# Thirteen held weight pieces instead of nine, and a last phase with its products in another order

### What is the reference?

```python
# 1. attention in windows: each chunk of 32 queries sees 8 memory keys and 56 keys around it, 8 heads of 64
# 2. x = attention output [3072, 512]
h = x @ w_in                                  # [3072, 2048]
g = (a0 + a1*h + a2*h**2 + a3*h**3) / (1 + |b0|*|h| + |b1|*h**2 + 1e-6)
x = g @ w_out                                 # [3072, 512]
# 3. soft mixture of 8 experts with 4 slots each (32 slots)
logits = x @ phi                              # [3072, 32]
d = softmax(logits, over the tokens)
slot_input = d.T @ x                          # [32, 512]
for e in range(8):
    h = relu(slot_input[e] @ w1[e])           # w1[e]: [512, 1024]
    slot_out[e] = h @ w2[e]                   # w2[e]: [1024, 512]
c = softmax(logits, over the slots)
out = c @ slot_out                            # [3072, 512]
```

### Which lines change?

- `dynamic_dma_scratch_size` goes from its default to 1024 bytes, and `part` and `dT` no longer have buffers: both lie over the columns of `cst` that held `phi`. The copy into `part` on ScalarE waits for the transpose of the `dT` of the tile before.
- `early` grows from 9216 to 13312 columns, `EARLY` from 9 to 13 pieces; the four more are read in steps 6 to 8 of the pipeline, two in a step.
- On TensorE, stage 8 stands before the turns of the second group; the row product (`slot_rows(0)`) stands in the middle of stage 13 and not before it; the first half of the combine, one block before, is cut in three: after stage 13, after stage 14, and in the middle of stage 15. The second half of the combine uses seven accumulator banks and not five.

```diff
-        early = sb("early", [P, 9216])
+        early = sb("early", [P, 13312])
...
-        part = sb("part", [P, P])
-        dT = sb("dT", [P, P])
...
+        part = dT = cst[:, 2 * P:2 * P + KD * NS]
...
-        EARLY, ATT, WF, LATE, LEFT_G, TMP = 9, 3, 16, 2, 2, 3
+        EARLY, ATT, WF, LATE, LEFT_G, TMP = 13, 3, 16, 2, 2, 3
...
-        o_bank = [at[:, 0, :], at[:, 1, :], gb[:, :], at[:, 2, :], sl[:, :]]
+        o_bank = [at[:, 0, :], at[:, 1, :], gb[:, :], at[:, 2, :], sl[:, :], hb[:, 0, :], hb[:, 1, :]]
+        o_banks = (5, 7)
...
-                if n < 7:
+                if n < 9:
                     for i in range(2 * (n - 2), min(2 * n - 2, EARLY)):
                         load_quarter(i // 4, i % 4)
...
-            def expert_out(stage):
+            def expert_out(stage, js=range(4)):
...
-                pe.wait_ge(stage_ready[stage], 64)
-                for j in range(4):
+                if js[0] == 0:
+                    pe.wait_ge(stage_ready[stage], 64)
+                for j in js:
...
-                i.then_inc(stage_used, 1)
+                if js[-1] == 3:
+                    i.then_inc(stage_used, 1)
...
-            def combine(ch):
+            def combine(ch, a):
                 cs = slice(HC * ch, HC * ch + HC)
-                pe.wait_ge(s_kept, ch + 1)
-                if ch == 0:
+                if a == 0:
+                    pe.wait_ge(s_kept, ch + 1)
+                if ch == 0 and a == 0:
                     pe.wait_ge(hT_act, 2)
                     pe.wait_ge(cT_act, 1)
                     pe.wait_ge(cT_dve, 1)
-                nb = len(o_bank)
-                for a in range(PAIRS // 4):
...
+                nb = o_banks[ch]
...
             expert_hidden(1, 2)
             expert_hidden(1, 3)
+            expert_out(8)
             expert_turns(1)
-            for stage in range(8, 13):
+            for stage in range(9, 13):
                 expert_out(stage)
+            expert_out(13, (0, 1))
             slot_rows(0)
-            expert_out(13)
-            combine(0)
+            expert_out(13, (2, 3))
+            combine(0, 0)
             expert_out(14)
-            expert_out(15)
+            combine(0, 1)
+            expert_out(15, (0, 1))
+            combine(0, 2)
+            expert_out(15, (2, 3))
             slot_rows(1)
-            combine(1)
+            for a in range(PAIRS // 4):
+                combine(1, a)
...
                 act.wait_ge(lg_psum, n + 1)
                 need(act, lT_psum, n)
+                need(act, dk_psum, n)
                 A(part[:, :], l_bank(n)[:, 0:P], ACT.Copy).then_inc(part_sb, 1)
...
-                    A(o_out(ch, j), o_bank[j % len(o_bank)], ACT.Copy).then_inc(o_act, 1)
+                    A(o_out(ch, j), o_bank[j % o_banks[ch]], ACT.Copy).then_inc(o_act, 1)
...
-                    V.tensor_copy(o_out(ch, j), o_bank[j % len(o_bank)]).then_inc(o_dve, 1)
+                    V.tensor_copy(o_out(ch, j), o_bank[j % o_banks[ch]]).then_inc(o_dve, 1)
...
-    nc = _bacc.Bacc("TRN2", target_bir_lowering=False, num_devices=1)
+    nc = _bacc.Bacc("TRN2", target_bir_lowering=False, num_devices=1, dynamic_dma_scratch_size=1024)
```

More of the change, by code:

```diff
@@ L649, in combine @@
                     pe.wait_ge(cT_dve, 1)
-                nb = len(o_bank)
-                for a in range(PAIRS // 4):
[L652 to L664, removed]
+                nb = o_banks[ch]
+                for m in range(2):
+                    for r in range(4):
+                        j = 4 * a + r
+                        q = PAIRS * ch + (j - nb if j >= nb else -1)
+                        if m == 0 and q >= 0:
+                            pe.wait_ge((o_dve, o_act)[q % 2], q // 2 + 1)
+                        if m == 0 and q >= 1:
+                            pe.wait_ge((o_act, o_dve)[q % 2], (q + 1) // 2)
+                        rows = slice(NS * r, NS * r + NS)
+                        i = mm(o_bank[j % nb][:, HC * m:HC * m + HC], cT[rows, 2 * a + m, :], s_rows[rows, cs],
+                               start=True, stop=True)
+                        if m == 1:
+                            i.then_inc(o_psums, 1)
             for kd in range(KD):
```

### What does the profiler show before the change?

One profiled execution on the slowest core, in us unless ns is written; L12 is line 12 of the kernel. 1 busy time (PEld: TensorE's weight loads), 2 busy tenths in 40 slices (PEclk: granted clock), 3 DMA queues, 4 the chain that ended last, 5 costly groups with the idle time before them and its releaser, 6 DMA issues.

```text
span 522.9 us, 15793 instructions
## 1 busy us (share of the span) xinstructions
PE 505.4 (97%) x6568; PEld 380.8 (73%) x6568; DVE 439.8 (84%) x821; ACT 399.3 (76%) x776; POOL 0.2 (0%) x4
## 2 busy tenths in 40 slices
PE   7899999999999999999999999999999999999984
PEld 7667777877787787778777777877787787643442
DVE  5898999999999999999999999999999999751132
ACT  1878989888988988898888889888988988821122
POOL 0000000000000000000000000000000000000000
PEclk9999999999999999999999999999999999999998
DMA  8982275345113221312221231322113125999998
GB/s 338 419 347 102 84 263 199 119 172 182 43 62 104 60 85 62 104 43 72 92 81 65 61 105 44 96 68 79 68 61 103 47 79 207 414 408 410 409 404 363
DMA packets 23398, 85.29 MB, mean 163 GB/s; under 512 B 2592, under 2 KB 2720, under 8 KB 21408
## 3 DMA queue, kind: packets, MB, share of 16 engines
q1 hardware_dynamic: 23184, 84.09, 43.9%
q10 hardware_dynamic: 144, 0.20, 0.1%
HBM read 77.99 MB, written 6.29 MB: 161 GB/s over the span
## 4 chain that ended last, share of the span: by engine, by line
PE 90%; DMA 4%; ACT 2%; DVE 1%; SPq 1%; issue 1%; DVEq 0%; ACTq 0%
PE hb L407 18%; PE hb L409 17%; PE hb L408 17%; PE gb L337 9%; PE sl L454 4%; PE at L337 4%; PE mb L431 4%; PE at L384 3%; PE at L360 3%; DMA place<-w 2%; DMA g<-w_in 2%; PE at L597 1%; PE hb L597 1%; PE mb L439 1%; PE hb L343 1%; SPq L256 1%
## 5 line engine op out<-in xcount | busy, mean ns | idle before, releaser
L407 PE MATMUL hb<-w_hi,x_hi 128*128 128x512 f32 x384 | 162.8, 424 | 1.6 <-DVE x_lo L924 1.6
L409 PE MATMUL hb<-w_hi,x_lo 128*128 128x512 f32 x384 | 152.0, 396 | 0.0
L408 PE MATMUL hb<-w_lo,x_hi 128*128 128x512 f32 x384 | 151.5, 394 | 0.0
L716 ACT ACTIVATE hs<-hb 128x512 f32<-128x512 f32 x96 | 57.1, 595 | 48.3 <-PE hb L409 47.0
L409 PEld LDWEIGHTS hb<-w_hi,x_lo 128*128 128x128 f32 x384 | 72.3, 188 | 17.7
L407 PEld LDWEIGHTS hb<-w_hi,x_hi 128*128 128x128 f32 x384 | 72.3, 188 | 15.9 <-issue 2.0
L408 PEld LDWEIGHTS hb<-w_lo,x_hi 128*128 128x128 f32 x384 | 72.6, 189 | 11.8
L933 DVE SCALAR_TENSOR_TENSOR h<-h,few,ab 128x512 f32<-128x512 f32 x96 | 71.8, 748 | 10.6 <-ACT h L720 10.4
L938 DVE SCALAR_TENSOR_TENSOR tt<-tt,cst,hs 128x512 f32<-128x512 f32 x96 | 72.2, 752 | 3.4
L725 ACT ACTIVATE h<-h,few 128x512 f32<-128x512 f32 x96 | 70.2, 731 | 5.8 <-DVE h L933 4.4
L948 DVE SCALAR_TENSOR_TENSOR g<-tt,cst,h 128x512 f32<-128x512 f32 x96 | 71.5, 746 | 2.3 <-ACT h L729 0.2
(11 more groups left out here) (150 smaller groups left out, 539.8 us busy)
## 6 DMA issues: line engine op xcount, KB each, us to landing
place<-w SPq DMA_DIRECT2D x60, 512.0 KB, 9.3
v_in<-v_windows SPq DMA_DIRECT2D x24, 520.0 KB, 3.6
kw<-k_windows SPq DMA_DIRECT2D x24, 512.0 KB, 4.4
qT<-q_t SPq DMA_DIRECT2D x24, 256.0 KB, 2.8
wout<-w_out_t SPq DMA_DIRECT2D x4, 1024.0 KB, 15.2
wout<-w_out SPq DMA_DIRECT2D x4, 1024.0 KB, 7.8
g<-w_in SPq DMA_DIRECT2D x3, 1024.0 KB, 10.7
out_dram<-o_c SPq DMA_DIRECT2D x6, 512.0 KB, 4.6
```

The lines of the kernel that those rows point to most:

```text
L407: mm(o, x_hi[:, p, xs], w_hi[:, f, kd, :], start=kd == 0, stop=False)
L408: mm(o, x_hi[:, p, xs], w_lo[:, f, kd, :], start=False, stop=False)
L409: i = mm(o, x_lo[:, p, xs], w_hi[:, f, kd, :], start=False, stop=kd == KD - 1)
```

### How fast was the old version?

| | |
|---|---|
| time, median of 3 runs | 524.55 us (524.44 to 525.28) |
| the profiled execution's own time | 524.7 us |
| its span in the profile | 522.9 us |
| TensorE busy | 505.4 us (97%) |
| VectorE busy | 439.8 us (84%) |
| ScalarE busy | 399.3 us (76%) |
| read from HBM, written | 77.99 MB, 6.29 MB |
| mean rate of the transfers | 161 GB/s over the span |

### What was expected?

Behind 440 us a full transfer stream, a count of bytes at some 409 GB/s, was taken to set the end: 524.55 - 5.1 for four pieces + 0.3 for a gap = 519.7 us, range 518.8 to 521.5 us.

### Faster or slower?

| | before | after |
|---|---|---|
| time, median of 4 runs | 524.87 us (524.44 to 525.28) | 520.58 us (520.38 to 521.12) |
| span of the profiled execution | 522.9 us | 518.8 us |
| TensorE busy | 505.4 us | 504.5 us |
| read from HBM, written | 77.99 MB, 6.29 MB | the same |

The account below looks back on a forecast made before the run.

Parts of the forecast that it names:

- The stream before 440 us has room, and places come free in time, so the stream stays full.: Pipeline: DMA engines have room for the four pieces; places free in the same order; stream should stay full, 5.1 us less.
- The extra wait before `part` costs some 0.3 us of TensorE and nothing of the stream.: Before `part`: the extra wait costs some 0.3 us of TensorE, not of the stream.
- A smaller scratch might hold fewer transfers outstanding and slow them.: Strongest opposing way: fewer outstanding transfers, rate 10% lower over 80 us, costs 8 us, giving 527.5 us; slower 0.03.
- TensorE keeps up, since eight stages, turns, row product and combine end near 505 us.: From w2 start at about 485.3 us, 1.8 us a stage: TensorE keeps up with data coming 5.1 us earlier.
- the sum: Whole kernel: 524.55 - 5.1 + 0.3 for a gap = 519.7 us.
- A gap of 0.3 us, up to 0.5, where the loads end.: Loads' end, 502.5 us: first stores ready just about then; gap of half a microsecond possible, 0.3 in the sum.
- The new order as a help that only starts the stores early.: Combine starting after stage 13 makes first stores ready about when loads end, at 502.5 us.
- The seven banks and the earlier stage 8 bring nothing that is seen.: Seven accumulator banks and earlier stage 8: nothing that can be seen in the time.

### Why was the prediction right, and which term was off?

The main cause of the gain is the number of bytes behind 440 us. In the kernel before, the DMA engines were busy there without a break, at some 409 GB/s, up to the end. Four pieces of 512 KB that are read earlier take 2.10 MB out of that stream, 5.1 us. The change took 520.58 us against 524.87 us: 4.3 us came out, and that much only because the new order on TensorE brings the last stores forward too. With half of the products of three stages left out as well, the kernel took 519.53 us against 524.68 us: then the 5.1 us came out whole.

- *The stream before 440 us has room, and places come free in time, so the stream stays full.* Right up to 500 us: with the change the share of time in which the DMA engines were busy was 1.03 (what the view shows when they are full) from 480 to 500 us, and TensorE's waits at the end of the pipeline did not grow by more than the extra wait ahead of `part`.
- *The extra wait before `part` costs some 0.3 us of TensorE and nothing of the stream.* Right in kind, and smaller: the slot products behind it began at 458.21 us and not at 458.04 us.
- *A smaller scratch might hold fewer transfers outstanding and slow them.* It did not: nine pieces with the small scratch and the new order took 524.42 us against 524.68 us, and its transfers ran at 408 to 409 GB/s from 440 to 500 us. The Trainium skill says in "SBUF — State Buffer", section "SBUF size: 192, 224, or 256?", that the 16 KiB of descriptor scratch hold the descriptors of transfers that GpSimd issues. The trace agrees as far as it goes: every piece and every store here is issued by SyncE.
- *TensorE keeps up, since eight stages, turns, row product and combine end near 505 us.* Right on the time: it ended stage 15 at 505.2 us, without one wait for a piece. But this is where the sum was off. The prediction compared the *last* eviction of the second half of the output columns, near 512 us, with the stream's end at 518 us and found six microseconds to spare. What counts is the *first* store of that half. It was issued at 509.2 us, and behind it stand six stores of 0.52 MB, 7.7 us at that rate. The 1.9 us that are left to the span, 518.8 us, are the start of the first store and the end of the last; in four other kernels that were run they were 1.8 to 2.2 us. This first store had moved by 3.2 us, not by 5.1.
- *A gap of 0.3 us, up to 0.5, where the loads end.* The mis-sized term: with the change the DMA engines run short twice, by 0.6 us at 500 to 504 us, ahead of and between the first half's stores, and by 1.0 us at 508 to 510 us, ahead of the second half's. The kernel before had lost 0.24 us in this way, and about 1.0 us in all is missing from the gain: the last piece landed 4.3 us earlier and not 5.1, and the span is 4.1 us shorter. With half of the products of three stages left out the first hole closed and the second shrank (share 0.84 in place of 0.54), and the time fell by 1.05 us, so TensorE's chain made the greater part of them. With 1.0 us in place of 0.3 the sum gives 520.45 us, and 520.58 us were measured.
- *The new order as a help that only starts the stores early.* It is worth far more together with the pieces than alone. The order alone took 524.42 us (0.3 us less than before), the pieces alone 522.81 us (1.9 us less), both together 4.3 us less. The order alone may be worth up to 0.6 us more than that, since TensorE's granted clock fell to 0.54 to 0.61 of full speed over 4 us in that kernel and its stream had a hole of 0.6 us. With the old order and the four more pieces the whole first combine stands before stages 14 and 15 and waits for its evictions (5.7 us in one block, against 3.3 us in three parts), the second half's first store comes at 511.5 us, and the DMA engines stand still for almost 2 us ahead of it.
- *The seven banks and the earlier stage 8 bring nothing that is seen.* Not tested apart, nor were the cuts in the combine and the place of the row product. TensorE began the stages on `w2` at 485.4 us and not at 487.1 us, and after the change its chain is one that sets the end, so the reason given for this (that only bytes count) no longer holds there.

### What carries over to other kernels?

Where the transfer stream is full to the last instruction, bytes moved out of that stretch are worth their number divided by the rate, until the chain that feeds the stores becomes the later one. So for the last phase two ends should be worked out: the bytes behind a point, and the *first* store of the last block plus everything that stands behind it. A reordering that gives nothing by itself can be what lets the other half of a change pay: here 0.3 and 1.9 us alone, 4.3 us together. The second end, as bytes behind that store divided by the rate and some 2 us more, met the span of five of the six kernels with the small scratch to 0.2 us; in the sixth, whose last packets trickled, it fell 0.6 us short.

### What did the runs show of the hardware that was not expected?

- With the new order and nine pieces TensorE waited 2.0 us for a piece and was busy for 2.02 of 4 us. Then the granted clock was 0.61 and 0.54 of full speed in two windows, so for most of them at the lower level of 1.2 GHz, while it was busy without a break (windows, columns as above):

```profile
494.00:496.00 2.00, 1.30 (x25) 0.52 (x16) 0.12 (x1) 0.00 (x0) 0.00 (x0) 1.00 1.05 414
496.00:498.00 2.00, 0.72 (x16) 0.42 (x16) 0.00 (x0) 0.00 (x0) 0.00 (x0) 1.00 1.01 399
498.00:500.00 2.00, 2.00 (x18) 0.80 (x14) 0.00 (x0) 0.38 (x1) 0.00 (x0) 0.61 1.02 408
500.00:502.00 2.00, 2.00 (x20) 0.94 (x16) 0.00 (x0) 0.00 (x0) 0.00 (x0) 0.54 1.03 391
```

  With thirteen pieces TensorE has no such pause and the clock stays at 1.00 until after 512 us. The lower clock cost this kernel's TensorE some 1.6 us: the row product took 1.04 us and not 0.63, the second half of stage 13 took 1.87 us and not 1.00, the first two of the combine 0.72 us and not 0.41. How much of that reached its time is open; the hole of 0.6 us in its stream bounds it. In the kernel before, TensorE waited 0.7 us for a piece (busy for 1.25 of 2 us) and the clock stayed at 1.00.
- In all seven profiles the span ends 0.73 to 0.76 us after the last packet of a store.
- The last stores can leave a thin remainder: 8 to 41 GB/s for a whole microsecond, in a kernel in which one read on VectorE was moved forward (520.88 us), though the first of its six last stores had been issued 0.5 us earlier than with the change, which ended with a clean edge.
- A single core moved 402 to 408 GB/s from 480 to 500 us in the seven profiles, nearly all of it loads, and 410 GB/s at 512 to 514 us with the change, all of it stores. The Trainium skill gives 425 GB/s for 16 MB on one core, for loads that GpSimd issues, in "DMA: Bandwidth & Descriptors", section "Bandwidth"; the 409 GB/s that the stream holds here over long stretches, with SyncE issuing, lie 4% under that.
